# Attention and two expert layers on one core: the last load of v ahead of the early expert's weights, whose splitting starts two units later

### Which function is being tuned?

```python
# attention: B, N, C = 2, 5056, 256
qn = q / (np.linalg.norm(q, axis=1, keepdims=True) + 1e-06)
kn = k / (np.linalg.norm(k, axis=1, keepdims=True) + 1e-06)
s = kn.transpose(0, 2, 1) @ qn / tau
a = softmax(s)                               # 256 x 256 for each b
x = (v @ a).reshape(B * N, C)                # 10112 tokens
# a layer of experts: D, E, F = 256, 8, 1024
logits = xn @ en.T / tau                     # second layer: x @ w_gate
expert_idx = np.argmax(logits, axis=1)
for e in range(E):
    mask = expert_idx == e
    h = np.maximum(x[mask] @ w1[e], 0.0)
    out[mask] = gate_w[mask, None] * (h @ w2[e])   # second layer: also times a sigmoid gate
```

### What does the change do?

The loads of the early expert's weights, with their wait for `early_chosen`, move from ahead of the last group of v to behind it. ScalarE rounds the eight pieces of these weights to their high halves in units 37 to 40 in place of units 35 to 40, and VectorE subtracts the four pieces of w1 in units 38 to 40 in place of 37 to 40. The number of instructions and of bytes stays as it was.

```diff
             for n in range(B * NG):
                 b, g = divmod(n, NG)
-                if n == 7:
-                    sp.wait_ge(norm_done, B)
-                    sp.wait_ge(early_chosen, 1)
-                    e = sp.value_load(early_i[0:1, 0:1], min_val=0, max_val=E - 1)
-                    sp.dma_start(w1_raw[:, 0, :, :], w1_d[0][e]).then_inc(early_in, 16)
-                    sp.dma_start(w2_raw[:, 0, :, :], w2_d[0][e]).then_inc(early_in, 16)
                 if n == 5:
...
                 if n >= 2:
                     sp.wait_ge(vt_done, PAIRS * (n - 1))
                 load_group(v_sb[:, n % 2, :], v[b], g, v_in[n % 2])
+            sp.wait_ge(norm_done, B)
+            sp.wait_ge(early_chosen, 1)
+            e = sp.value_load(early_i[0:1, 0:1], min_val=0, max_val=E - 1)
+            sp.dma_start(w1_raw[:, 0, :, :], w1_d[0][e]).then_inc(early_in, 16)
+            sp.dma_start(w2_raw[:, 0, :, :], w2_d[0][e]).then_inc(early_in, 16)
...
-            EARLY_AT = {35: (0,), 36: (1,), 37: (2,), 38: (3,), 39: (4, 5), 40: (6, 7)}
+            EARLY_AT = {37: (0,), 38: (1, 2), 39: (3, 4), 40: (5, 6, 7)}
...
-                if u > UNITS - WPIECES:
-                    early_w1_piece(u - (UNITS - WPIECES + 1))
+                for i in {38: (0,), 39: (1,), 40: (2, 3)}.get(u, ()):
+                    early_w1_piece(i)
```

### What did one profiled run look like?

The page is one execution under the profiler, slowest core; times in us unless marked ns, Lnnn a source line. Parts: engine busy times, 40 slices in busy tenths (PEclk is TensorE's granted clock), DMA queues, the critical chain, the costliest instruction groups (busy, mean ns, idle before and its releaser), DMA issues.

```text
span 1310.5 us, 27774 instructions
## 1 busy us (share of the span) xinstructions
PE 1233.1 (94%) x9764; PEld 1208.0 (92%) x9765; DVE 721.5 (55%) x2527; ACT 480.0 (37%) x1146; POOL 324.6 (25%) x457
## 2 busy tenths in 40 slices
PE   7997858899999999999999959999999999999995
PEld 6887758799999999999999959999999999999995
DVE  5678857335565565755655641444544464444454
ACT  6557854232233233422322312323322343223342
POOL 1004756211212212122222222222222222122222
PEclk9999989898999999999999978999999999999998
DMA  8745565866311111111111149411111131111131
GB/s 318 282 155 195 187 220 193 281 235 213 114 37 46 45 39 48 34 50 43 39 50 41 41 139 328 151 49 49 40 45 46 49 103 46 44 49 44 45 101 33
DMA packets 76445, 139.76 MB, mean 107 GB/s; under 512 B 8772, under 2 KB 55759, under 8 KB 75376
## 3 DMA queue, kind: packets, MB, share of 16 engines
q1 hardware_dynamic: 49088, 84.29, 19.7%
q0 software_dynamic: 12192, 31.74, 6.7%
q10 hardware_dynamic: 15120, 23.16, 5.2%
HBM read 103.11 MB, written 38.30 MB: 108 GB/s over the span
## 4 chain that ended last, share of the span: by engine, by line
PE 88%; DVE 5%; ACT 2%; DMA 2%; issue 1%; SPq 1%; POOL 0%; DVEq 0%; ACTq 0%; POOLq 0%
PE ps L1762 34%; PE ps L1749 33%; PE ps L1527 5%; PE ps L1686 4%; PE ps L1695 3%; PE ps L1561 3%; PE ps L1645 1%; DMA v_sb<-in_v_dram 1%; PE ps L1582 1%; DVE arena L1113 1%; DVE h_lo L1108 1%; DMA arena<-in_k_dram 1%; PE ps L1634 1%; ACT L818 0%; PE ps L1543 0%
## 5 line engine op out<-in xcount | busy, mean ns | idle before, releaser
L968 ACT ACTIVATE h_hi<-ps 128x256 fp32r<-128x256 f32 x608 | 233.7, 384 | 612.2 <-PE ps L1749 612.2
L1762 PE MATMUL ps<-w_hi,h_hi 128*128 128x256 f32 (+1 forms) x1216 | 352.4, 290 | 0.0
L1762 PE MATMUL ps<-w_hi,h_lo 128*128 128x256 f32 (+1 forms) x1216 | 346.7, 285 | 0.0
L1762 PE MATMUL ps<-w_lo,h_hi 128*128 128x256 f32 (+1 forms) x1216 | 346.0, 285 | 0.0
L1749 PE MATMUL ps<-xT_hi,w_hi 128*128 128x256 f32 x1216 | 343.8, 283 | 0.8 <-issue 0.8
L1749 PE MATMUL ps<-xT_hi,w_lo 128*128 128x256 f32 x1216 | 343.2, 282 | 0.0
L1749 PE MATMUL ps<-xT_lo,w_hi 128*128 128x256 f32 x1216 | 343.2, 282 | 0.0
L1377 DVE SCALAR_TENSOR_TENSOR h_lo<-ps,h_hi 128x256 fp32r<-128x256 f32 x624 | 260.3, 423 | 113.1 <-ACT h_hi L968 95.2
L1749 PEld LDWEIGHTS ps<-xT_hi,w_hi 128*128 128x128 f32 x1216 | 230.2, 189 | 0.9 <-issue 0.9
L1749 PEld LDWEIGHTS ps<-xT_lo,w_hi 128*128 128x128 f32 x1216 | 229.9, 189 | 0.0
L1749 PEld LDWEIGHTS ps<-xT_hi,w_lo 128*128 128x128 f32 x1216 | 229.9, 189 | 0.0
(11 more groups left out here) (265 smaller groups left out, 1635.4 us busy)
## 6 DMA issues: line engine op xcount, KB each, us to landing
x_in<-dispatched SPq DMA_DIRECT2D x79, 264.0 KB, 2.7
raw<-in_moe_w_dram ACTq DMA_DIRECT2D x14, 1024.0 KB, 8.1
arena<-in_moe_w_dram SPq DMA_DIRECT2D x12, 1024.0 KB, 10.2
arena<-in_q_dram SPq DMA_DIRECT2D x13, 640.0 KB, 4.3
arena<-in_k_dram SPq DMA_DIRECT2D x13, 640.0 KB, 5.5
raw<-in_moe_w_dram SPq DMA_DIRECT2D x8, 1024.0 KB, 7.5
v_sb<-in_moe_w_dram SPq DMA_DIRECT2D x6, 1024.0 KB, 5.6
v_sb<-in_v_dram SPq DMA_DIRECT2D x4, 1280.0 KB, 6.5
```

Source lines behind the costliest of these rows:

```text
L968: nc.scalar.activation(h_hi[:, c, :], h_ps(c, SUB * P), ACT.Relu).then_inc(h_hi_ready[c], 1)
L1762: last = T.matmul(big_y_ps(s, width), h_halves[h][:, c, s * P:(s + 1) * P], w2_halves[w][:, par, c, 0:width], start=(c == 0 and at == 0), ...
```

### What were the times without the change?

| what | before |
| --- | --- |
| time, median of 3 | 1312.0 us (1310.22 to 1317.73) |
| the profiled execution, its time and its span | 1312.25 us, 1310.5 us |
| mean granted TensorE clock | 0.976 |
| busy: PE, DVE, ACT, POOL | 94%, 55%, 37%, 25% |
| share of the chain that ended last: PE, DVE, ACT, DMA | 88%, 5%, 2%, 2% |
| median from issue to landing, whole-group loads of v (1280 KB) | 6.5 us |
| first matmul of the first early tile (L1645) | 202.44 us from the start |

### Did it help?

The edit saved 0.89% of the run time.

The changed kernel takes 1302.05 us (median of six, 1301.12 to 1302.61) against 1312.93 us (median of six, 1310.22 to 1317.73) for the kernel before: 0.9911 of it, with a 95% interval of 0.9889 to 0.9932, so 10.9 us less. The fastest readings of the two lie 9.1 us apart, the two profiled executions 11.1 us.

A forecast was written before the change was run, and what follows sets the result against it. The end of the stage over v was taken as bound by VectorE's routing and, in one place, v's last load, not TensorE; from 1312.0 us, -10.3 + 0.9 = -9.4 us gave 1302.6 us, range 1299 to 1307.

The forecast's parts named there:

- The load is free to go about 10 us earlier: Last load of v: asks only for unit 29's transposes, lands near 162 us, before its reader at about 172.5 us.
- the pitch of the routing groups: End of the stage over v: two groups plus choosing the expert take 26.1 in place of 36.39 us, gaining 10.3 us.
- refilling the pipeline: After TensorE's 7.8 us stall for v: the pipeline's refilling, included in the 10.3 us gain.
- The packed weight pieces: Last four units of v: VectorE is saturated, a 0.6 us subtraction no longer hides; 0.9 us charged.
- The scatters of routed rows: Behind the routing: the scatters follow it and have slack; no cost charged.
- From the early tiles on everything shifts: From the early tiles to the kernel's end: everything shifts by -10.3 + 0.9 = -9.4 us.
- The strongest way to slower: End of stage: packed rounding and subtraction bind, stall returns before first early tile, colder TensorE clock; 1319 us; slower 0.02.

### Why was the prediction right?

The forecast was 1302.6 us, and 1302.05 us came out. **The main cause is that the last load of v stood in SyncE's program behind the early expert's 2 MB of weights and the wait for their choice.** (The early expert is the one with the most tokens so far; its weights are loaded ahead of time for the two early tiles that follow the stage over v.) The load of v landed at 180.29 us while TensorE wanted it at 172.5 us. With it issued at 154.90 us instead, the wait of 7.8 us goes, and with it 2.3 us of its aftermath, most of which, by the traces, is TensorE at half its clock. With this part of the change alone the kernel took 1301.85 us; with the other part alone 1314.86 us, against 1313.05 us for the kernel before on the same chip.

That the forecast came within 0.6 us is partly luck. It set out from 1312.0 us and took off 9.4 us; the median of the kernel before came out 0.9 us higher and the gain 1.5 us larger, and the readings of that kernel are spread over 7.5 us.

Step by step:

- *The load is free to go about 10 us earlier, and then lands before its reader wants it.* Right: it went 11.8 us earlier, and no wait for v is left.
- *The gain is the pitch of the routing groups, 10.3 us, and not the wait of 7.8 us.* Right in size: the two groups took 26.31 us in place of 36.39 us, 10.1 us less and 2.3 us more than the wait. The forecast put this rest down to refilling the pipeline. The traces show another cause for most of it: TensorE ran the 4.7 us behind the wait at a granted clock of 0.50, and the two units of v there took it 6.43 us in place of 4.40 us, 2.0 of the 2.3 us. ScalarE and VectorE had run dry too (7.45 and 7.35 us idle ahead of the unit that was late), but the chain of these two units runs through TensorE alone. No run changed the clock by itself.
- *The packed weight pieces cost 0.9 us.* Oversized. From the last routing step to the first early tile it is 10.82 us after and 10.48 us before, so 0.34 us. With the loads in the new order in both, the way from the routing step at 155 us to the first early tile takes 37.13 us with the later splitting and 36.91 us with that of before: 0.22 us. The two whole times (1302.05 and 1301.85 us) don't tell them apart. The later splitting isn't needed: with the earlier one the first rounding, at 177.4 us, finds its weights landed.
- *The scatters of routed rows follow the routing and have slack.* Nearly none. After the change the last scatter (218.39 us, 4.91 us to landing) stands on the chain, where before VectorE's plan of the tiles and the addresses that SyncE works out from it stood there. From the first early tile to the transposes of the short tiles it is 34.07 us, before 33.72 us, so 0.35 us of the gain is lost again.
- *From the early tiles on everything shifts.* Right. Up to the first early tile the shift between the traces is 10.23 us, of which 0.49 us was there at 155 us, before the change acts; so the stage gave 9.74 us where 9.4 us were forecast. The other 0.87 us of the 11.1 us between the spans lie behind it. That rest took 1108.06 us before and 1107.19 us after. Three other kernels, with other orders of load or splitting, needed from 1107.3 to 1107.8 us for it, and one 1111.5 us, so a difference of this size can't be put down to the change.

Why was the load late, the wait or the bytes? Mostly the bytes. With the wait for the choice kept ahead of v and the weights put behind it, v was in time in the profiled execution (1301.95 us; the median of six was 1305.0 us, 8 us under the kernel before); with 1 MB of weights ahead TensorE waited 3.8 us (1309.06 us), with 2 MB 7.8 us. The wait for the choice took the margin: v was then issued at 165.5 us and landed at 172.1 us, for a reader at 172.3 us. By the medians on one chip the wait alone costs about 3 us (1305.0 against 1301.85 us with v ahead of it). The Trainium skill, page "DMA: Bandwidth & Descriptors", section "Two DMAs through the same engine are not ordered", says that within one queue of one DMA engine descriptors start in order, though they may complete out of it. The trace agrees on the start: v behind nothing landed within 6.6 us though 2 MB were queued after it, and each MB ahead of it cost about 3.5 us.

On TensorE's pace after the wait, the Trainium skill, page "TensorE: Matmul & The Clock Gate", Part 1, calls the throttled state the default, which activity lifts. The trace agrees: 0.50 (1.2 GHz) right behind the wait, and 1.00 from 187 to 190 us.

The strongest way to slower, that the rounding and subtraction of the weights, packed into fewer units, bind the end of the stage and bring the wait back in another place, hardly came: TensorE waited 3.4 us for the first early tile's input, 2.6 us before, but the whole stretch from the last routing step to that tile grew by only 0.34 us.

### What carries over to other kernels?

One engine's program of loads is one queue in two ways: a wait in it holds back all that follow, and the bytes in it go ahead of those that follow. Put what has an early reader and no condition ahead of what has a condition and a late reader, and compare each load's issue with the moment when its buffer came free: here 166.74 us against about 155.4 us, the end of the last transposes that read it. The price of such a stall is read from the pitch of a step that recurs (36.39 against an undisturbed 26.1 us), not from the wait alone (7.8 us): a stall can leave TensorE at half its clock when the work comes back.

### What did the runs show of the hardware?

The granted clock can fall although the profile shows TensorE busy all the time. In the kernel with only the splitting changed, 32 narrow matmuls (128x16 outputs, L1634) are followed by the next tile. Its chain in order of time, and its stretches:

```profile
545.09 4.47 PE ps L1634 x32
549.56 7.90 PE ps L1749 x48
```

```profile
547.50:549.50 2.00, 2.00 (x11) 2.00 (x11) 1.69 (x4) 0.00 (x0) 1.17 (x1) 0.50 0.00 0
549.50:552.00 2.50, 2.50 (x13) 2.50 (x13) 0.50 (x2) 0.66 (x2) 0.16 (x1) 0.50 0.01 3
```

In the trace of the kernel before the same pieces take:

```profile
545.46 3.48 PE ps L1634 x32
548.94 5.83 PE ps L1749 x48
```

That is 3.1 us more for the same work, with PE busy throughout and the granted clock at 0.50 in these two stretches and still in the next, up to 554 us. The same narrow matmuls ran at 1.00 in the kernel before, so they alone don't bring the fall; what does is open. The longer readings of the kernel before (1313.7 to 1321 us) also have a lower mean granted clock (0.975 to 0.968, against 0.976 to 0.977 for those up to 1313.11 us). That they come from such places is likely, but wasn't traced.
